# Block attention and two feed-forward layers: first units and token blocks moved into the attention and its drain

## What was changed

- The transposed probabilities (pth, ptl) are stored as the 128 by 128 tiles that exist, row tile after row tile, and not in frames of 640 columns; the output matmuls read several tiles by a stride, and the last chunk has 128 columns instead of 256. This frees memory, and the token blocks xch, xcl and xt get a place of their own.
- Attention results go out in 16 transfers, one for each pair of heads, through a ring of two tiles (before: four, one for each batch).
- Weights of units 0 and 1 are loaded, summed and split beside attention steps 60 to 91, the mixing weights are made at step 40, and the first token blocks at steps 114 to 146.
- The products of units 0 and 1 are put between the attention work of the drain's first 12 iterations, with the copies and sums that belong to them. TensorE no longer waits for the last head before them, but at the first use of banks 6 and 7 after the gated units.
- In every later phase the second unit's weights are split during the phase before (in the down phase at f == 5, in the w_out phase at c == 3), not in the phase's first unit.

```diff
-        pth = [sb(f"pth{h}", [P, CHUNKS, FRAME], F32R) for h in range(2)]
-        ptl = [sb(f"ptl{h}", [P, CHUNKS, FRAME], F32R) for h in range(2)]
-        x1b = sb("x1b", [P, 2, DC, S])
+        pth = [sb(f"pth{h}", [P, WIDE], F32R) for h in range(2)]
+        ptl = [sb(f"ptl{h}", [P, WIDE], F32R) for h in range(2)]
+        x1p = sb("x1p", [P, X1_RING, S])
...
+            def pair_out(n):
+                b, c = divmod(n, DC)
+                sp.wait_ge(o_ok, 2 * n + 2)
+                sp.dma_start(x1d[:, c, S * b:S * b + S], x1p[:, n % X1_RING, :]).then_inc(x1_out[n % X1_RING], 16)
...
-                    for lo, hi in ((max(64, P * c), 384), (384, FRAME)):
...
+                    for tiles in (range(c, 3), range(max(c, 3), CHUNKS)):
                         for x, half in enumerate((pth, ptl)):
...
+                            moving = half[g % 2][:, AT[tiles[0]] + P * c:AT[tiles[0]] + P * c + P]
+                            if len(tiles) > 1:
+                                moving = half[g % 2][:, lo:lo + apart * len(tiles)]\
+                                    .rearrange("p (j n) -> p j n", n=apart)[:, :, P * c:P * c + P]
...
-            pe.wait_ge(exp_ok, STEPS)
-            pe.wait_ge(pt_lo, 6 * HEADS)
-            pe.wait_ge(o_ok, HEADS)
...
+        def with_act(act, t, qk_ps):
+            # t == 64, 68, 72: hi_a(0), hi_s(0), hi_4(0); t == 82, 86, 90: the same of unit 1
+            if t == 116:
+                act.wait_ge(xb_in, 16)
+            if t in (116, 118):
+                hi_b11(0, (t - 116) // 2)
+            if t in (117, 119):
+                hi_t1(0, (t - 117) // 2)
+            for c in range(2):
+                first = 122 + 14 * c
+                if t == first:
+                    x_act_b21(act, 0, c)
+                if t == first + 1:
+                    hi_b22(0, c)
+                if t in (first + 5, first + 6, first + 7):
+                    hi_t(0, c, t - first - 5)
+            k = t - STEPS
+            if k == 1:
+                act.wait_ge(qk_ps, STEPS)
+                copy_of(0, "a", s1b, 1, c11_ok, s1_ok)
...
+            if k == 6:
+                hi_a(act, 2)
+            if k == 7:
+                copy_of(1, "a", s1b, 1, c11_ok, s1_ok)
+                hi_s(act, 2)
...
+        def with_pe(pe, t, exp_ok, pt_lo):
+            k = t - STEPS
+            if k == 0:
+                pe.wait_ge(exp_ok, STEPS)
+                p1(0)
+            # k == 1 to 5: p5(0), p2(0), p6(0), p3(0), p7(0); k == 6: p1(1)
+            if k == 7:
+                pe.wait_ge(pt_lo, 6 * HEADS)
+                p5(1)
+            # k == 8 to 11: p4(0) and p6(1), p2(1), p3(1), p7(1)
...
-            def unit(n):
-                more = n + 1 < UNITS * SUPERS
-                before = not first_of_phase(n)
...
+        def act_unit(n):
+            before = not first_of_phase(n)
+            more = before and n + 1 < UNITS * SUPERS
...
+                        if f == 5:
+                            second_hi(n0 + 2 * GUNITS + UUNITS * (e + 1) + 1)
...
+                        if f == 5:
+                            second_lo(n0 + 2 * GUNITS + UUNITS * (e + 1) + 1)
```

More of the change, by code:

```diff
@@ L44, with attention @@
 XSPLITS, XSUMS = 14, 8
-def attention(nc, block, q, k, v, x1d, o_ok, x1_out, tail_act, tail_dve, tail_sp):
+def attention(nc, block, q, k, v, x1d, o_ok, x1_out, with_act, with_dve, with_pool, with_pe, with_sp):
     PAIRS = HEADS // 2
@@ L191, in _ @@
                 pair(n, last=(n == PAIRS - 1))
[L192 to L195, removed]
+                with_sp(sp, n)
+            for n in range(PAIRS - 3, PAIRS):
+                pair_out(n)
         @block.gpsimd
@@ L706, in build @@
         mixed = sb("mixed", [P, ROWS, DM], F32, later)
+        pb = later.enter_context(nc.psum_tensor("pb", [P, 8, 512], F32))
         later.close()
-        attention(nc, block, q, k, v, x1d, o_ok, x1_out, tail_act, tail_dve, tail_sp)
-        pb = ctx.enter_context(nc.psum_tensor("pb", [P, 8, 512], F32))
         BANK = [{"a": 0, "b": 1, "c": 2}, {"a": 3, "b": 4, "c": 5}]
@@ new lines, in c21 @@
+        def c21(n):
+            gv, up = pair_of(n)
+            if kind(n) == "gate":
+                act.wait_ge(pd[4], n + 1)
+                if gv:
+                    act.wait_ge(v21_ok, gv)
+                if n % UNITS == 0 and n:
+                    act.wait_ge(rr_lo, up)
+                nc.scalar.activation(gate[:, 3, :], bank(n, "a"), ACT.Sigmoid).then_inc(g21_ok, 1)
+            if kind(n) == "up":
+                act.wait_ge(pd[4], n + 1)
+                nc.scalar.activation(rh[:, up % UUNITS, 3, :], bank(n, "a"), ACT.Relu).then_inc(r21_hi, 1)
@@ new lines, in act_unit @@
+        def act_unit(n):
+            before = not first_of_phase(n)
+            more = before and n + 1 < UNITS * SUPERS
+            if more:
+                hi_a(act, n + 1)
+                hi_s(act, n + 1)
+            copy_of(n, "a", s1b, 1, c11_ok, s1_ok)
+            copy_of(n, "b", s5b, 5, c22_ok, s5_ok)
+            if before:
+                c21(n - 1)
+            if more:
+                hi_4(act, n + 1)
+            if before and kind(n - 1) == "val":
+                hidden_hi(n - 1)
+            copy_of(n, "a", u2b, 6, c12_ok, u2_ok)
+            if before:
+                rest(n - 1)
@@ new lines, in second_hi, with lo_piece, c11 @@
+        def second_hi(n):
+            if n < UNITS * SUPERS:
+                hi_a(act, n)
+                hi_s(act, n)
+                hi_4(act, n)
+        def lo_piece(c):
+            dve.wait_ge(c_hi, c + 1)
+            nc.vector.tensor_tensor(cl[:, c % CRING, :], craw[:, c % CRAW, :], ch[:, c % CRING, :].bitcast(F32),
+                                    ALU.subtract).then_inc(c_lo, 1)
+        def c11(n):
+            gv, up = pair_of(n)
+            dve.wait_ge(pd[2], n + 1)
+            dve.wait_ge(s1_ok, n + 1)
+            if kind(n) == "val":
+                dve.wait_ge(grest_ok, gv + 1)
+            elif kind(n) == "gate" and n % UNITS == 0:
+                if n:
+                    dve.wait_ge(rr_lo, up)
+            elif kind(n) == "gate":
+                dve.wait_ge(h_lo, gv)
+            elif n % UNITS == 2 * GUNITS:
+                dve.wait_ge(h_lo, gv)
+            elif n % UNITS == 2 * GUNITS + 1:
+                dve.wait_ge(v21_ok, gv)
+            else:
+                dve.wait_ge(rr_lo, up - 1)
+            nc.vector.tensor_tensor(c_buffer(n)[:, 0, :], bank(n, "c"), s1b[:, :], ALU.add).then_inc(c11_ok, 1)
@@ new lines, in dve_unit @@
+        def dve_unit(n):
+            before = not first_of_phase(n)
+            more = before and n + 1 < UNITS * SUPERS
+            if before:
+                c22(n - 1)
+                if kind(n - 1) == "val":
+                    gated_rest(n - 1)
+            if more:
+                lo_a(dve, n + 1)
+                lo_s(dve, n + 1)
+            if before and kind(n - 1) == "val":
+                gated_21(n - 1)
+            if before and kind(n - 1) == "up":
+                r21(n - 1)
+            if more:
+                lo_4(dve, n + 1)
+            if before and kind(n - 1) == "val":
+                hidden_lo(n - 1)
+            c11(n)
+            c12(n)
+            if before and kind(n - 1) == "up":
+                r_rest(n - 1)
@@ new lines, in second_lo, with three @@
+        def second_lo(n):
+            if n < UNITS * SUPERS:
+                lo_a(dve, n)
+                lo_s(dve, n)
+                lo_4(dve, n)
+        def three(acc, lhs, rhs, start, stop):
+            nc.tensor.matmul(acc, lhs[1], rhs[0], start=start, stop=False, skip_group_check=True)
+            nc.tensor.matmul(acc, lhs[0], rhs[1], start=False, stop=False, skip_group_check=True)
+            return nc.tensor.matmul(acc, lhs[0], rhs[0], start=False, stop=stop, skip_group_check=True)
@@ new lines, in product, with blocks @@
+        def product(n, j, x, start, stop):
+            r, w, b = n % 2, W_OF[j], X_OF[j]
+            for c in range(2):
+                mm = three(bank(n, x), (uh[r][:, w, c, :], ul[r][:, w, c, :]), (xch[:, b, c, :], xcl[:, b, c, :]),
+                           start and c == 0, stop and c == 1)
+            mm.then_inc(pd[j], 1)
+        def blocks(n, j):
+            s, at = divmod(n, UNITS)
+            if at == 0 or at == 2 * GUNITS:
+                pe.wait_ge(x_lo, XSPLITS * (2 * s + (at > 0)) + X_LO[j])
@@ new lines, in after_down, with p4, p1 @@
+        def after_down(n, i):
+            s, at = divmod(n, UNITS)
+            e = E * s + (at - 2 * GUNITS) // UUNITS if at >= 2 * GUNITS else E * s
+            if e:
+                pe.wait_ge(mix_ok, ROWS * (e - 1) + i + 1)
+        def p4(n):
+            blocks(n, 4)
+            pe.wait_ge(w4_lo, n + 1)
+            pe.wait_ge(c22_ok, n + 1)
+            product(n, 4, "a", False, True)
+        def p1(n):
+            s, at = divmod(n, UNITS)
+            pe.wait_ge(wa_lo, n + 1)
+            blocks(n, 1)
+            if n >= 2:
```

(173 more changed lines are left out.)

520 lines of the change are left out of this document (194 added, 326 removed).

## The program it belongs to

```python
# attention: 4 x 8 heads, 576 tokens, 64 wide; a token sees its own block of 64 and those before
scores = where(block_i >= block_j, q @ k.T / 8, -1e9)
attn = exp(scores - max); attn /= sum + 1e-9
x = (attn @ v) as (2304, 512)
# gated layer
x = (sigmoid(x @ w_gate) * (x @ w_val)) @ w_out              # 512 -> 1536 -> 512
# experts
p = domain_probs / (sum + 1e-9)
out = sum over e of p[:, e] * (max(x @ w1[e], 0) @ w2[e])    # 512 -> 1024 -> 512, 4 experts
```

## Baseline

| | |
|---|---|
| median of 3 runs | 1495.35 us (1494.45 to 1496.03) |
| profiled execution, own time | 1492.58 us |
| its span in the profile | 1490.8 us |
| TensorE busy | 1421.8 us, 95% |
| VectorE busy | 906.5 us, 61% |
| ScalarE busy | 724.9 us, 49% |
| GpSimd busy | 422.9 us, 28% |
| mean granted TensorE clock | 0.989 |

### Its profile

One profiled execution on the slowest core, in us unless ns is written; L12 is line 12 of the kernel. 1 busy time (PEld: TensorE's weight loads), 2 busy tenths in 40 slices (PEclk: granted clock), 3 DMA queues, 4 the chain that ended last, 5 costly groups with the idle time before them and its releaser, 6 DMA issues.

```text
span 1490.8 us, 22232 instructions
## 1 busy us (share of the span) xinstructions
PE 1421.8 (95%) x7816; PEld 1287.8 (86%) x7816; DVE 906.5 (61%) x1561; ACT 724.9 (49%) x1472; POOL 422.9 (28%) x665
## 2 busy tenths in 40 slices
PE   5999989599999999999999999999999999999999
PEld 4777777499998889888999989888889999888897
DVE  4888878677546447376773637364767637364463
ACT  4888867466444334253662524242546536253341
POOL 3555555244202213031440203031134303021110
PEclk9999999699999999999999999999999999999999
DMA  7878796122204122132222222131222312031212
GB/s 172 187 172 209 183 240 153 39 80 86 85 29 142 43 71 77 38 100 83 65 79 85 85 72 78 36 109 41 78 85 71 99 43 85 31 111 43 71 36 78
DMA packets 200958, 136.76 MB, mean 92 GB/s; under 512 B 65904, under 2 KB 170384, under 8 KB 200848
## 3 DMA queue, kind: packets, MB, share of 16 engines
q1 hardware_dynamic: 200784, 135.31, 32.5%
q0 software_dynamic: 64, 0.04, 0.1%
HBM read 97.55 MB, written 9.44 MB: 72 GB/s over the span
## 4 chain that ended last, share of the span: by engine, by line
PE 67%; DVE 4%; POOL 3%; ACT 3%; issue 2%; DMA 1%; SPq 0%; ACTq 0%; POOLq 0%; DVEq 0%
PE pb L1056 23%; PE pb L1058 22%; PE pb L1057 22%; DVE ul L608 2%; ACT uh L588 1%; DMA craw<-in_moe_w_dram 1%; POOL us L688 1%; POOL us L683 1%; POOL us L686 1%; POOL us L684 1%; ACT uh L581 1%; ACT s1b L786 1%; DVE xcl L542 0%; DVE hl L942 0%; ACT hh L816 0%
## 5 line engine op out<-in xcount | busy, mean ns | idle before, releaser
L1056 PE MATMUL pb<-xch,ul 128*128 128x384 f32 x1176 | 401.0, 341 | 24.0 <-ACT s1b L786 14.9
L1058 PE MATMUL pb<-xch,uh 128*128 128x384 f32 x1176 | 394.4, 335 | 0.0
L1057 PE MATMUL pb<-xcl,uh 128*128 128x384 f32 x1176 | 394.1, 335 | 0.0
L683 POOL TENSOR_TENSOR us<-ura 128x256 f32<-128x256 f32 x84 | 62.4, 743 | 882.7 <-DVE ul L608 880.1
L1056 PEld LDWEIGHTS pb<-xch,ul 128*128 128x128 f32 x1176 | 221.1, 188 | 47.3 <-issue 21.2
L1058 PE MATMUL pb<-ch,rh 128*128 128x512 f32 x576 | 224.7, 390 | 0.0
L1057 PE MATMUL pb<-cl,rh 128*128 128x512 f32 x576 | 224.5, 390 | 0.0
L1056 PE MATMUL pb<-ch,rl 128*128 128x512 f32 x576 | 224.1, 389 | 0.0
L1057 PEld LDWEIGHTS pb<-xcl,uh 128*128 128x128 f32 x1176 | 221.4, 188 | 0.4
L1058 PEld LDWEIGHTS pb<-xch,uh 128*128 128x128 f32 x1176 | 221.2, 188 | 0.0
L894 DVE TENSOR_TENSOR cl<-craw,ch 128x512 fp32r<-128x512 f32 x132 | 88.8, 687 | 122.2 <-ACT ch L780 122.1
(11 more groups left out here) (101 smaller groups left out, 2615.1 us busy)
## 6 DMA issues: line engine op xcount, KB each, us to landing
ura<-in_moe_w_dram SPq DMA_DIRECT2D x96, 256.0 KB, 3.0
craw<-in_moe_w_dram SPq DMA_DIRECT2D x96, 256.0 KB, 2.7
ura<-in_moe_w_gate_dram SPq DMA_DIRECT2D x36, 256.0 KB, 3.3
ura<-in_moe_w_val_dram SPq DMA_DIRECT2D x36, 256.0 KB, 3.2
craw<-in_moe_w_out_dram SPq DMA_DIRECT2D x36, 256.0 KB, 3.1
qhl<-qth SPq DMA_DIRECT2D x32, 144.0 KB, 2.7
qhl<-qtl SPq DMA_DIRECT2D x32, 144.0 KB, 2.6
qlh<-qtl SPq DMA_DIRECT2D x32, 144.0 KB, 2.6
```

The source lines that it names most:

```text
L683: nc.gpsimd.tensor_tensor(us[:, 0, :], a21, a22, ALU.add).then_inc(us_ok, 1)
L1056: nc.tensor.matmul(acc, lhs[1], rhs[0], start=start, stop=False, skip_group_check=True)
L1057: nc.tensor.matmul(acc, lhs[0], rhs[1], start=False, stop=False, skip_group_check=True)
L1058: return nc.tensor.matmul(acc, lhs[0], rhs[0], start=False, stop=stop, skip_group_check=True)
```

## Timing with the edit

New time over old: 0.9827, so faster.

The changed kernel takes 1468.8 us (1468.38 to 1470.92, 4 runs) against 1494.9 us (1492.0 to 1496.03, 4 runs) for the kernel before on the same chip: a ratio of 0.9827, 95% interval 0.9813 to 0.9841, 26 us faster. The profiled execution took 1468.38 us, its span is 1466.6 us. TensorE is busy 1418.0 us, now 97% of the span, and its mean granted clock is 0.995. The trace of the kernel before (1492.58 us) lies 2.3 us under its median, so the traces show 24.2 us of the difference and the medians 26.

A forecast was written before the change was run, and what follows sets the result against it. The prediction took TensorE, busy 95% of the span, to bound the kernel; 1495.4 - 19 (drain) - 11 (phase starts) + 6 (attention) gave about 1471 us, range 1458 to 1486.

The forecast's parts named there:

- The phase starts: Starts of the later phases, from 336 us on: splitting weights a phase earlier removes most waits for ScalarE's s1b copy, 11 us gained.
- The drain: End of the attention, from 262 us to the end of unit 1: both units' work fills TensorE's waits, about 19 us gained.
- The attention: Attention steps: the added token-block and weight work makes them 6 us longer in sum.
- token-block work: Attention: 22 VectorE operations of 0.55 us, 12 us, fall in 32 steps with 7 us idle: 5 us longer.
- slower case: Attention and drain: added work delays steps by its whole length, TensorE stalls at each drain copy as before: 1504 us; slower 4%.
- The two units' weights: Attention: about 5 us of VectorE work in 27 steps nearly fits in the idle share, costing 1 us.

## Looking back

### Why the prediction was right in its sum, and not in its terms

**Main cause.** The change made the kernel 26 us faster (1468.8 against 1494.9 us; forecast 1471, range 1458 to 1486). Its largest part is the smallest edit: with the second units' weights split a phase early and nothing else changed, the kernel took 1475.1 us, 20 us less than before. The whole move of work from the drain into the attention is worth the other 6: the traces show 24.0 us gained between the last scores and unit 2, and 17.5 us paid for them in the attention.

**The phase starts: right place, too small.** The forecast took 11 us, from the 13.9 us of idle time that the row of TensorE's group put down to ScalarE's s1b copy. It was 17.7 us. A row's idle time is less than what a stop costs: where the timeline shows 0.95 us idle, the starts of the matmuls are late by 1.24 us, the restart counted. Over the 14 later phase starts the whole gain was 18.9 us, 1.35 us each, and 1.2 us were lost again in unit 2, behind the drain.

**The drain: right in direction, wrong in its cause.** The forecast was 19 us, because TensorE's work of two units would fill its waits and keep its clock. It was 24.0 us. With the two units put behind the drain, but their preparation still made beside the attention, the kernel took 1473.4 us, only 4.6 us more than the changed one. The drain was 30 us long because the token blocks and the weights of unit 0 stood in the in-order programs of VectorE and ScalarE between the attention's last operations; without them it is 12.8 us, and the granted clock stays at 1.00, the 2.4 GHz level, where the 31 us of drain had 0.67 on the mean, a mixture of the 1.2 and 2.4 GHz levels with stops of up to 6.1 us between. That was 20.2 of the 24.0 us. Filling the drain was worth 3.8 us, and 2.3 us if unit 2, slower by 1.5 us behind it, is counted in. The Trainium skill, Perfetto Trace Analysis, Optimization Strategy, says that where the most contended engine changes from one regime to the next, interleaving the regimes may help. The traces agree for the products put into the drain, with 3.8 us, but what was put beside the steady attention, where VectorE was already 85% busy, made it 17.5 us longer.

**The attention: the term that failed.** The forecast said 6 us: 12 us of token-block work into 7 us of idle time, and the weights nearly free. It was 17.5 us, nearer the 24 us of the forecast's slower case (each operation delays the steps by its whole length) than its 6. The reason was not that idle time can't be filled at all. Twenty idle VectorE operations of 0.62 us, one in each step, made the steps 7.5 us longer for 12.4 us of work; ScalarE's cost 0.29 and GpSimd's 0.02 of their time. The token blocks' VectorE work cost 5.3 us (the stretch with it made narrow), as forecast. What was left out of the sum or too small in it:

- ScalarE's 14 copies of token blocks, 2.2 us (the stretch with them made narrow).
- The mixing weights, 3.2 us: seven small operations, of which the second to the fourth each wait for the one before. Moved away, those five steps took 7.7 us again, not 10.9; in a trace in which the granted clock did not fall there they took 9.6 with them. The sum had no term for them.
- The two units' weights, 4.8 us in place of 1: the sum had VectorE's work against its idle share, but ScalarE's splits of the same weights and 1 MB of loads come with it. How the 4.8 us divide among these was not tried; with VectorE's part moved to GpSimd 3.6 us stayed.
- The wait for the first token load, 5.0 us in five steps. A wait of that size stood there before, for a late load of queries, so it adds little to the 17.5; with the load in four the attention ended 2.9 us earlier.
- About 1.4 us in steps 10 to 15, where the granted clock was 0.57 from 32 to 36 us. The kernel with the compact tiles alone does not show it. But the kernel before with idle operations from step 40 on does, in steps that the operations do not touch: 8.8 us against 7.3, at a granted clock of 0.50 in those 4 us. So it comes without the moved work. What brings it stays open, as does how the last microsecond or so divides.

**Why the sum came out.** Errors of +11.5 in the attention, -5 in the drain and -6.7 in the phases nearly cancel: forecast 24 us, spans 24.2 us. That the middle of the range was met is luck. With the phase starts as forecast the kernel would have come out near 1476 us, still inside it. The slower case of 1504 us also wanted TensorE to stall in the drain at each copy as before; its waits there fell from 17.5 to 2.3 us.

### What to carry to other kernels

Before filling a hole on the bounding engine, ask what stands in the programs of the engines that feed it: taking that work out of the drain gave 20.2 us, filling the hole 3.8 us. Work that nobody waits for, put beside a pipeline whose VectorE is 85% busy, cost 0.6 of its time there, and each chain of small dependent operations or late load cost extra (up to 3.2 and 5.0 us here), so put it where the feeding engines are slack, or a phase early, and issue big loads in pieces behind the small ones that somebody waits for: spreading the loads and moving the mixing weights brought the kernel to 1460.4 us.

### What the hardware showed

- VectorE's subtraction of 384 columns with both inputs in SBUF took 550 ns in the drain and 642 ns on the mean beside the attention. The Trainium skill, SBUF — State Buffer, Who interferes with whom, states that a VectorE instruction with two SBUF inputs contends with a GpSimd instruction that reads SBUF. The trace agrees, operation by operation. Of the 14 such subtractions beside the attention, the two with no GpSimd operation beside them took 549 and 548 ns, and the seven that took 620 to 1056 ns all had one; five with one beside them took no longer than 555 ns. The longest, and one without, in the timeline of the changed kernel:

```profile
234.58 1.06 DVE L574 TENSOR_TENSOR xcl<-xb,xch 128x384 fp32r<-128x384 f32 x1
237.32 0.55 DVE L574 TENSOR_TENSOR xcl<-xb,xch 128x384 fp32r<-128x384 f32 x1
```

```profile
234.48 0.74 POOL L236 TENSOR_SCALAR probs<-probs,rinv 128x576 f32<-128x576 f32 x1
235.21 0.58 POOL L222 TENSOR_SCALAR vs<-vn 128x128 fp32r<-128x128 f32 x1
```

- In the kernel before, records of matmuls with 128 output columns are as long as those with 256 (282 and 312 ns against 285 and 313). By the starts they are not equal: in the last chunk of the changed kernel the two of 128 columns start 0.06 us apart, where two of 256 start 0.12 us apart. The saving did not show in the time, with the other changes to the tiles: 1494.96 against 1495.58 us.
- A load of 1.5 MB ahead of two of 256 KB in the same queue made ScalarE wait 5.0 us for them, and TensorE 3.4 us, in the kernel with the mixing weights made late; in the changed kernel TensorE's waits at the two such places were 1.2 and 0.8 us. With the order turned round they were gone, and the kernel took 1466.8 us against 1468.8.
